# Attention on one core: products with the values in two blocks of three key tiles, two row maxima beside each key tile

## What was changed

The products with the values come in two blocks of three key tiles for each head (behind key tile 0 of the next head and behind key tile 3) in place of three blocks of two. The denominators and the turned row of maxima join the block behind key tile 3, and the cluster products that behind key tile 0 of the odd heads. Two maxima products go with each key tile, where there had been three, three, two, two, none and two. The row of maxima is turned into bank 3 (256 columns) and bank 7 (512 columns), and is copied by two instructions. The roundings of a pair's heads on ScalarE are placed anew, and what prepares the first MLP (squares, root, normalising, rounding) moves with the slots.

```diff
--- before.py
+++ after.py
@@ -58,8 +58,10 @@
             return [sem(f"{name}{i}") for i in range(n)]
 
         psum = ctx.enter_context(nc.psum_tensor("psum", [P, 8, 512], F32))
-        ps_max = [psum[:, 3 + i, 0:HALF] for i in range(NM)]
-        ps_m = psum[0:1, 3:5, 0:HALF]
+        ps_max = [psum[:, 4 - i, 0:HALF] for i in range(NM)]
+
+        ROW = 2 * P
+        ps_m = [psum[0:1, 3, 0:ROW], psum[0:1, 7, 0:S - ROW]]
         ps_cluster = psum[:, 7, 0:2 * TG]
         ps_den = psum[:, 7, 0:HALF]
 
@@ -677,8 +679,9 @@
                 act.wait_ge(m_turned, h + 1)
                 act.wait_ge(rounded, N_RND * (h // 2) + 4)
                 wait(act, scored, U * (h - 3))
-                s.activation(q2[h // 2 % 2][0:1, h % 2, :].rearrange("o (e q) -> o e q", e=2), ps_m,
-                             ACT.Copy).then_inc(m_copied, 1)
+                for e in range(2):
+                    s.activation(q2[h // 2 % 2][0:1, h % 2, ROW * e:S if e else ROW], ps_m[e],
+                                 ACT.Copy).then_inc(m_copied, 1)
 
             def sign_of_max(G):
                 act.wait_ge(cl_pool, 3 * (G - 1) + 1)
@@ -765,9 +768,13 @@
                     if odd and kt == 1:
                         sign_of_max(G)
                     if even:
-                        for n in {0: (0,), 1: (1, 2), 2: (3,), 3: (4,), 5: (5,)}.get(kt, ()):
+                        for n in {0: (0, 1, 2), 3: (3, 4)}.get(kt, ()):
                             round_heads(G, n)
-                    if kt == 4 and live(h + 1):
+                    if h % 2 and 1 <= (h + 1) // 2 < NPAIR and kt == 0:
+                        round_heads((h + 1) // 2, 5)
+                    if h == 14 and kt == 3:
+                        root(0)
+                    if kt == 3 and live(h + 1):
                         copy_m(h + 1)
                     if odd and kt == 5:
                         one_hot(G)
@@ -775,11 +782,9 @@
                         square(0, kt - 3)
                         if kt == 5:
                             square(0, 3)
-                    if h == 14 and kt == 3:
-                        root(0)
-                    if h == 15 and kt < 2:
-                        round_x(0, 2 * kt)
-                        round_x(0, 2 * kt + 1)
+                    if h == 15 and kt in (2, 3):
+                        round_x(0, 2 * kt - 4)
+                        round_x(0, 2 * kt - 3)
                     if h == BH - 1 and kt in (1, 3):
                         round_wi(0, kt // 2, kt // 2, IN1)
                     if h == BH - 1 and kt == 5:
@@ -1198,34 +1203,33 @@
                 GR = (h + 2) // 2
                 rows = h % 2 == 0 and 1 <= GR < NPAIR
                 if h == BH - 1:
-                    add_last(1)
-                    rest_of_wi(0, 0, 0, IN1)
-                    add_last(2)
-                for w in range(2, U):
-                    if live(h + 1):
-                        take_max(h + 1, w)
-                    if rows and w == 4:
-                        turn_rows(GR)
-                    if odd and GO > 1 and w == 4:
-                        cluster_max(GO)
-                    if h == 14 and w == 10:
-                        mean_squares(0, psum[:, 7, G_TOK - 4:G_TOK])
-                if live(h + 1):
-                    join_max(h + 1)
-                if odd:
-                    first_max(GO)
-                if h == 14:
-                    reciprocal_rms(0)
-                if live(h - 1):
-                    finish(h - 1)
-                if h == 14:
                     dve.wait_ge(rr_wide, 1)
                     dve.wait_ge(par_in, 3 * DMA)
                     for c in range(DT):
                         normalise(0, c, psum[:, 7, :])
+                    add_last(1)
+                    rest_of_wi(0, 0, 0, IN1)
+                    add_last(2)
+                for w in range(4, U):
+                    if live(h + 1):
+                        take_max(h + 1, w)
+                    if rows and w == 5:
+                        turn_rows(GR)
+                    if odd and GO > 1 and w == 5:
+                        cluster_max(GO)
+                if live(h + 1):
+                    join_max(h + 1)
+                if h == 14:
+                    mean_squares(0, psum[:, 7, G_TOK - 4:G_TOK])
+                if odd:
+                    first_max(GO)
+                if live(h - 1):
+                    finish(h - 1)
+                if h == 14:
+                    reciprocal_rms(0)
                 if live(h + 2):
-                    take_max(h + 2, 0)
-                    take_max(h + 2, 1)
+                    for w in range(4):
+                        take_max(h + 2, w)
             add_last(3)
             add_last(4)
             add_last(5)
@@ -1589,7 +1593,7 @@
                 k, q = slice(P * kt, P * kt + P), slice(HALF * e, HALF * e + HALF)
                 t.matmul(psum[:, n % NS, 0:HALF], k1[p][0:KR, i, k], q1[p][0:KR, i, q], start=True, stop=False)
                 if kt == 0 and e == 0:
-                    pe.wait_ge(m_copied, h + 1)
+                    pe.wait_ge(m_copied, 2 * (h + 1))
                 t.matmul(psum[:, n % NS, 0:HALF], k2[p][:, i, k], q2[p][:, i, q], start=False, stop=True
                          ).then_inc(scored, 1)
 
@@ -1599,15 +1603,16 @@
 
             def maxima(h, w):
                 G, i, p = h // 2, h % 2, h // 2 % 2
+                if w == 1:
+
+                    wait(pe, m_copied, 2 * h - 1)
                 if w == 0:
-
                     if G == 0:
                         pe.wait_ge(placed_first[i], N_P1)
                         pe.wait_ge(rounded, 6 if i else 3)
                     else:
                         pe.wait_ge(placed1[p], placed1_by(G))
                         pe.wait_ge(rounded, N_RND * G + 5 + i)
-                    wait(pe, m_copied, h)
                 if h == 0 and w > 0:
                     keep_running(G_TOK)
                     keep_running(2 * P)
@@ -1649,9 +1654,11 @@
                 pe.wait_ge(m_set, h + 1)
                 if h == 0:
                     pe.wait_ge(const_dve, N_CONST_DVE)
+
+                wait(pe, rden_set, 4 * (h - 2) + 1)
                 for j in range(KT):
-                    last = t.matmul(ps_m[:, j // 3, P * (j % 3):P * (j % 3) + P], m_row[:, j:j + 1], ident_r[:],
-                                    start=True, stop=True)
+                    to = ps_m[j // 2 > 0][:, P * (j % 2 if j < 2 else j - 2):][:, 0:P]
+                    last = t.matmul(to, m_row[:, j:j + 1], ident_r[:], start=True, stop=True)
                 last.then_inc(m_turned, 1)
                 if h == 0:
                     for n in range(4):
@@ -1695,61 +1702,57 @@
                                     start=True, stop=True)
                 last.then_inc(rr_wide, 1)
 
+            MAX_AT = ((4, 5), (6, 7), (8, 9), (10, 11), (0, 1), (2, 3))
+            MAX_AT_FIRST = ((2, 3, 4), (5, 6, 7), (8, 9), (10, 11), (), (0, 1))
+
             def slot(h, kt):
 
-                first = {0: 2, 1: 5, 2: 8, 3: 10}.get(kt)
-                top = live(h + 1) and first is not None
-                if kt == 5:
-
-                    if h == FIRST:
-                        first_clusters()
-                        pe.wait_ge(const_dve, N_CONST_DVE)
-                        pe.wait_ge(still_set, 1)
-                        for n in range(5):
-                            keep_running(G_TOK)
-                    elif h % 2 == 0 and (h + 4) // 2 < NPAIR:
-                        cluster((h + 4) // 2)
-                    if h == -2:
-                        for n in range(17):
-                            keep_running(G_TOK)
-                    if h == 14:
+
+                of = h + (2 if kt > 3 else 1)
+                some = MAX_AT_FIRST[kt] if of == 1 else MAX_AT[kt]
+                if not live(of):
+                    some = ()
+                if (h, kt) == (FIRST, 5):
+                    first_clusters()
+                    pe.wait_ge(const_dve, N_CONST_DVE)
+                    pe.wait_ge(still_set, 1)
+                    for n in range(5):
+                        keep_running(G_TOK)
+                if (h, kt) == (-2, 3):
+                    cluster(1)
+                    for n in range(17):
+                        keep_running(G_TOK)
+                if live(h):
+                    scores(h, kt, 0)
+                for w in some[:1]:
+                    maxima(of, w)
+                if live(h):
+                    scores(h, kt, 1)
+                for w in some[1:]:
+                    maxima(of, w)
+
+                if kt == 0 and live(h - 1):
+                    if h % 2 and (h + 3) // 2 < NPAIR:
+                        cluster((h + 3) // 2)
+                    for j in range(3, KT):
+                        pv(h - 1, j)
+                    if h == BH - 1:
                         pe.wait_ge(rden_set, 4 * 13 + 1)
                         widen_rr(0, 7)
-                    if live(h + 2):
```

(36 more changed lines are left out.)

## What the kernel has to compute

```python
q_assign = argmax(q_n . c_n), k_assign = argmax(k_n . c_n)     # 16 clusters for each head
mask = q_assign[:, None] == k_assign[None, :]
scores = where(mask, q @ k.T / 8, -1e9)
scores = scores - max(scores, axis=-1)
attn = exp(scores); attn = attn / (sum(attn) + 1e-9)
out = attn @ v                                                 # then gated MLP, then squared-ReLU MLP
```

## Baseline

| | |
|---|---|
| measured time, median of 3 | 774.18 us |
| the profiled execution: its own time, its span | 774.53 us, 772.9 us |
| TensorE busy over the span | 756.5 us (98%) |
| TensorE busy, 100.0 to 125.7 us (a pair of heads) | 25.46 us |
| GpSimd busy, VectorE busy, ScalarE busy, same stretch | 24.24, 19.09, 17.62 us |
| granted clock of TensorE, same stretch | 1.00 |
| waits of TensorE's maxima products (L1616) for the transfer k<-k, 30 to 255 us | 2.5 us, 3 times |
| GpSimd, mean of one addition for the denominators (L581) | 1831 ns |
| turned rows ready, first row transfer issued, in the pair shown below | 131.12 us, 131.20 us |

### Profiler output for the unedited kernel

The page is one execution under the profiler, slowest core; times in us unless marked ns, Lnnn a source line. Parts: engine busy times, 40 slices in busy tenths (PEclk is TensorE's granted clock), DMA queues, the critical chain, the costliest instruction groups (busy, mean ns, idle before and its releaser), DMA issues. The chain is left out here.

```text
span 772.9 us, 10945 instructions
## 1 busy us (share of the span) xinstructions
PE 756.5 (98%) x3677; PEld 584.5 (76%) x3677; DVE 586.1 (76%) x918; ACT 382.5 (49%) x628; POOL 206.1 (27%) x151
## 2 busy tenths in 40 slices
PE   6899999999999999999999999999999999999998
PEld 4666666665657888888888888888888878888886
DVE  6587768776768554567888999999888898888644
ACT  5566766677574222344444443332356463353543
POOL 4589999999970100200000000000000000000000
PEclk9999999999999999999999999999999999999999
DMA  4434434442404323133223222121224112201242
GB/s 154 116 99 117 118 99 129 118 114 62 144 17 151 115 81 109 55 109 102 88 82 109 69 82 82 41 82 53 71 83 123 54 53 72 82 27 42 96 149 96
DMA packets 35921, 70.48 MB, mean 91 GB/s; under 512 B 6120, under 2 KB 10216, under 8 KB 35872
## 3 DMA queue, kind: packets, MB, share of 16 engines
q1 hardware_dynamic: 35248, 69.05, 28.8%
q10 hardware_dynamic: 624, 0.82, 0.3%
HBM read 52.50 MB, written 3.15 MB: 72 GB/s over the span
## 5 line engine op out<-in xcount | busy, mean ns | idle before, releaser
L1060 DVE TENSOR_REDUCE m_half<-psum 128x1 f32<-128x384 f32 x192 | 104.4, 557 | 51.7 <-PE psum L1616 51.0
L581 POOL TENSOR_TENSOR arena<-arena 128x768 f32<-128x768 f32 x75 | 137.3, 1831 | 19.9 <-ACT arena L660 15.8
L660 ACT ACTIVATE arena<-psum 128x384 f32<-128x384 f32 x192 | 87.6, 486 | 58.8 <-PE psum L1593 56.6
L1616 PE MATMUL psum<-k,q 80*128 80x384 f32 x192 | 72.2, 377 | 3.6 <-DMA k<-k 2.5
L1626 PE MATMUL psum<-arena,vv 128*64 128x384 f32 x384 | 72.6, 499 | 0.0
L1590 PE MATMUL psum<-q,k 81*128 81x384 f32 x192 | 66.0, 344 | 0.5 <-DMA q<-q 0.5
L1593 PE MATMUL psum<-q,k 128*128 128x384 f32 x192 | 65.1, 339 | 0.1
L1616 PEld LDWEIGHTS psum<-k,q 80*128 80x128 f32 x192 | 35.9, 187 | 36.3 <-issue 22.9
L1346 DVE TENSOR_TENSOR spare<-spare,psum 128x512 f32<-128x512 f32 (+1 forms) x63 | 51.1, 811 | 10.7 <-PE psum L1788 10.0
L1285 DVE TENSOR_TENSOR k<-raw_all,q 128x512 fp32r<-128x512 f32 x56 | 38.6, 689 | 25.7 <-ACT q L833 25.6
L833 ACT ACTIVATE q<-raw_all 128x512 fp32r<-128x512 f32 x56 | 35.1, 626 | 35.8 <-PE psum L1813 19.3
(11 more groups left out here) (276 smaller groups left out, 1860.5 us busy)
## 6 DMA issues: line engine op xcount, KB each, us to landing
raw_all<-w_dram SPq DMA_DIRECT2D x120, 256.0 KB, 2.7
raw_all<-qk_dram SPq DMA_DIRECT2D x8, 768.0 KB, 4.7
raw_all<-w_dram SPq DMA_DIRECT2D x12, 512.0 KB, 3.6
spare<-w_dram SPq DMA_DIRECT2D x20, 256.0 KB, 3.2
vv<-v_dram SPq DMA_DIRECT2D x8, 384.0 KB, 3.4
q<-lo SPq DMA_DIRECT2D x8, 384.0 KB
x_t<-misc SPq DMA_DIRECT2D x32, 96.0 KB, 2.2
k<-lo SPq DMA_DIRECT2D x8, 378.0 KB
```

The lines of the kernel that those rows point to most:

```text
L581: g.tensor_tensor(acc[h % 2][:], first[:], p_of(h, i)[:], ALU.add).then_inc(added, 1)
L660: s.activation(p_of(h, kt)[:, HALF * e:HALF * e + HALF], psum[:, n % NS, 0:HALF], ACT.Exp, scale=SCALE).then_inc(exped, 1)
L1060: d.tensor_reduce(m_half[:, w // 2, w % 2:w % 2 + 1], ps_max[w % NM], AX.X, ALU.max).then_inc(max_taken, 1)
L1616: t.matmul(ps_max[w % NM], q1[p][0:KM, i, P * j:P * j + P], k1[p][0:KM, i, HALF * f:HALF * f + HALF], start=True, stop=True).then_inc(max_ ...
```

## Measured

Change in run time: +1.2%.

The changed kernel takes 783.87 us (median of 4 runs, 782.42 to 785.03) against 774.04 us before in the same comparison: a ratio of 1.0115, 95% interval 1.0098 to 1.0132, or 9.8 us slower. The whole difference lies in the heads: in the two profiled runs the first product of the MLPs starts at 242.37 us instead of 232.69 us, 9.7 us later.

What follows compares the result with a forecast made beforehand. TensorE was taken to bound the heads; 7.6 us of new key waits against 3.6 us of saved switches, some waiting perhaps taken up, meant about 3 us more: 777.0 us, range 770.8 to 780.5 us.

Steps and rivals of the forecast that it cites:

- TensorE bounds the heads: Over the attention heads TensorE is busy almost throughout and sets the time; the change only moves its products.
- fewer switches between short products and blocks of values: Three value blocks per head become two, so some 15 switches of about 0.24 us go, saving 3.6 us.
- the maxima of a new pair would ask too early for the keys: At each next pair's first row of maxima, TensorE asks at about 9.3 us; keys land 9.9 us after the value block starts.
- 7.6 us of new waiting: Over seven pairs: three times 1.3 and four times 0.8, plus 0.5 us in the first pair.
- its subtractions: Keys' need at 10.6 us, less cluster products 0.79, three short products 0.53 and one switch, gives about 9.3 us.
- an undisturbed pair: A pair whose key transfer chain is undisturbed: said to wait 0.6 us, but entered in the sum at 0.8.
- the balance of two terms: Over the heads, 7.6 us of new key waits against 3.6 us of saved switches: about 3 us more expected.
- does not forbid: GpSimd, with about 24 us of work per 25.5 us pair of heads, was said to allow the saving.
- The rival of the prediction: Earlier key roundings and value blocks land transfers earlier; only switches count, 771.0 us; faster by over 0.2% had chance 0.29.

## Review

### Why the prediction was right in its direction and too low by 7 us

The changed kernel took 783.87 us; 777.0 us had been predicted, at most 780.5 us.

The cause outright: the new order asks for the next pair's keys earlier than SyncE's queue can deliver them, and, as soon as that wait is gone, for exponentials of the following head earlier than ScalarE, behind its roundings and GpSimd's long chain, can give them. TensorE idles for either, and behind some of the gaps its clock halves. Two changes took the two limits away. For the keys, the products for the row maxima read constant tiles from the second pair on and waited for nothing: 780.78 us. For GpSimd, two of its five additions for a head were cut from 768 to 8 columns: 782.85 us. With both the kernel took 772.07 us, 11.8 us less than as it was.

- The prediction said that TensorE bounds the heads and that fewer switches between short products and blocks of values save 3.6 us. This held as far as it can be read. With both limits taken away and a square root moved out of the way the changed kernel took 769.14 us, and the kernel before, with the same two limits taken away but the root in its place, 773.17 us: 4.0 us less, of which the moved root may own a part. A pair of heads took 25.0 against 25.7 us with the two limits away.
- It said that the maxima of a new pair would ask too early for the keys, while the chain of nine transfers keeps its pace. This held as a mechanism: in a steady pair TensorE asks 9.35 us after the block of values starts (at 92.43 and 83.08 us), where 9.3 had been forecast, and the keys are there after 10.0 us, where 9.9 had been read. The size was off: 7.6 us of new waiting were summed, and 4.1 us came (from 2.5 to 6.6 us). Of the three pairs that had waited already, the first waited 2.0 us longer (0.95 to 2.91 us; 1.8 had been summed), one 0.8 us longer, and the last 0.7 us less (1.30 to 0.65 us), where 1.3 more had been summed for each; three others waited 0.7 us, and one did not wait. The sum was also uneven in itself: its subtractions (10.63 - 0.79 - 0.53 - 0.24) give 9.1 us and not 9.3, and it took 0.8 us for an undisturbed pair, which goes with 9.1, beside 1.3 us, which goes with 9.3.
- The step that failed is the balance of two terms, new waits for keys against saved switches: it put at nothing the clock (4.7 us) and the waits for exponentials (3.7 us), without a reason. By the measured keys and the estimated switches alone the change would have cost 4.1 - 3.6 = 0.5 us. That the kernel became slower by 9.8 us, and so most of the right direction, comes from the two terms that were left out.
- The clock: TensorE was granted 0.999 of it before and 0.993 after, 0.006 x 782 us = 4.7 us. After the 2.91 us wait its products ran at half clock from 39.1 to about 46 us, which costs 3.4 us. With products on constant tiles filling that wait the clock stayed full in the profiled run, and the kernel, with 14 products more, took 781.63 us. The Trainium skill, page "TensorE: Matmul & The Clock Gate", Part 1, says that the full clock is what activity earns and that the throttled state is the default, with 1.2 and 2.4 GHz as the two levels. By that rule an idle TensorE loses its clock; the trace agrees, with granted 0.50 behind that wait and 1.00 where it was filled.
- The waits for exponentials: ScalarE's order was read as a minor part of the diff. In head 10, behind three roundings in a row, TensorE waited 1.20 us, and at head 14, behind the square root and its tables, 1.63 us; a later wait of 0.70 us stayed when the root was moved. Moved behind the last key tile, in the kernel without the two other limits, the square root gave back 2.9 us, 1.4 us of it waits and the rest clock. The roundings put back in their old places alone gave 781.86 us, a gain that is not clear of the noise: other waits for exponentials came in their place (7.7 us in all). A table load took 1.28 us on the trace. The Trainium skill, page "ScalarE: Activation LUTs", section "What ACT_TABLE_LOAD costs", gives about 1283 ns for the load, and the trace agrees.
- That GpSimd, with 24 us of work per pair of 25.5, "does not forbid" a shorter pair failed too, though it shows only once the keys wait no more. It was judged by its total. What counts is a chain: in the kernel with the constant tiles GpSimd starts on an even head 1.43 us late, for an exponential behind three roundings on ScalarE, works 13.8 us without a gap through the cluster difference, ScalarE's sign waits for that and TensorE for the exponential behind the sign. With the keys' wait removed alone, the pair of heads took 26.2 us as before that removal; with the lighter GpSimd as well it took 25.0 us. In the kernel before, with the constant tiles, the same lighter GpSimd changed 773.73 to 773.17 us and left the pair at 25.7 us, so the chain became a limit with the new order. That the roundings start the delay is read from the timelines and was not tested by itself.
- The rival of the prediction, that earlier roundings would bring the keys earlier, fell: the roundings were not the last link, the row transfers were. The keys' transfer was issued right behind the last row transfer (at 34.33 us, when that ended at 34.29) and landed 3.5 us after its issue, as before.

### What to carry to other kernels

When a rearrangement shortens the path of the busiest engine by a few per cent, follow each helper's chain to the point where its result is asked for, and compare that moment before and after; a helper's total load says little. If two helpers are late by about the same amount, mending one shows little (3.1 us for the keys, 1.0 us, within the noise, for GpSimd) and mending both shows the whole (11.8 us), so such causes have to be tested together and with a control. A block of long products is also cover for the other engines' extra work: a block taken away takes the cover with it. And price an idle gap of TensorE above its length, as the clock may halve behind it, and compare single runs of the same granted clock where the medians differ by 1 or 2 us.

### What the runs showed of the hardware that was not expected

- Half clock came after a gap of 2.91 us had ended: TensorE was busy again from 37.9 us and the clock fell at 39.1 us, to rise at about 46 us. Such a gap can cost more than its length: 2.9 us of waiting, 3.4 us of clock.
- A gap of 1.2 us was followed by half clock once and not another time. In the changed kernel half clock began at 168.8 us, after a wait that ended at 167.5 us; with products filling the wait of the first pair the same head had the same late exponential (a wait of 1.21 us, to 164.6 us), and the clock stayed full from 160 to 180 us.
- It takes no long gap. In the kernel before with constant tiles and the lighter GpSimd, the profiled run fell to half clock at about 27.5 us, behind a wait of 0.68 us (1.0 us idle in all from 24 to 28 us), and was granted 0.86 from 25 to 50 us, which is 3.5 us. Runs of one kernel differ by this: of that kernel's ten runs the two that were granted 0.994 took 775.9 and 776.1 us, and those granted 0.999 or more 771.7 to 773.3 us.
- One switch from short products to a full-precision block and back costs about 0.24 us by the distances of the starts. By this estimate two fewer in a pair of heads make 0.5 us of the 0.7 us by which the pair became shorter with both limits gone (25.7 to 25.0 us); where the rest comes from is not shown.
